# Linear attention, two networks and a router on one core: q and k laid out in both orders, weights in slabs, compact state

## The chip, the core and the metric

One core of a Trainium2 chip runs the whole program. Its engines work side by side and meet at semaphores: TensorE (PE; PEld is its weight load), VectorE (DVE), ScalarE (ACT), GpSimd (POOL) and SyncE (SP), which here only issues DMAs. The metric is the device time of one execution in microseconds (us), median over runs.

## The reference

q, k and v are [4, 8, 768, 64] (batch, heads, tokens, head size), f32.

```
gamma = 1.0 - 2.0 ** (-5.0 - arange(8));  scale = 1 / sqrt(64)
for t in range(768):                       # attention with a decaying state
    state = gamma * state + outer(k[t], v[t])          # per batch and head, 64 x 64
    y[t] = scale * q[t] @ state
x = y as [3072, 512]
h = x @ w_in;  g = max(h, 0) + alpha * min(h, 0);  x = g @ w_out      # 512 -> 2048 -> 512
xn, en = x and expert_emb divided by their norms
logits = xn @ en.T / tau;  e = argmax;  gate = softmax(logits)[e]     # 8 experts
out = gate * (max(x @ w1[e], 0) @ w2[e])                              # 512 -> 1024 -> 512
```

## The kernel before

**Chunks.** The 768 tokens of each batch are cut into 6 chunks of 128; one chunk c holds 4 x 128 = 512 tokens (`TB`). For every chunk there is an attention stage and a stage of the first network. Chunks 0, 1 and 5 are written out, 2 to 4 are a hardware loop. After chunk 5 the last router step builds a table of expert tiles (128 tokens each), and then the expert tiles run to the end.

**Attention** (`attention` of the tensor block) works in units, one per pair of heads `hp` (4 per chunk, unit number u = 4c + hp). A unit has these groups on TensorE, each over the 4 batches:
- `transposes` (L451): q and k, loaded with tokens on partitions, are transposed through PSUM into `qT` and `kT`; ScalarE copies them out (`copies`, L1076).
- scores (L467): `kT` by `qT`, 64 rows (one head) each, all batches of head 0, then all of head 1, into two banks. VectorE multiplies each bank by the decay mask (L752, two instructions) into `Am`.
- to state (L479): decayed k (`ks`) by v, a 128x128 block of both heads, of which VectorE takes the two 64x64 blocks of the diagonal into the state `St` (`move_state`, L739 and L741). `St` has 128 columns per batch, with zeros off the diagonal. There is none in the last chunk.
- from state (L492): `St` by `qTs` (q decayed by GpSimd, L1283), from chunk 1 on, and values (L496): v by `Am`, added in the same bank, 64 output partitions per head, heads alternating. ScalarE copies the result to `x_hi` (L1088), VectorE makes the rest `x_lo` (L758).

f32 matmuls appear as two instructions each, transposes as one. The decay of k is done by GpSimd and VectorE in parts (`key_decay`, L304).

**Router work of the chunk before** lies in units 0 and 1: row transposes (`router_transpose`, L511), each followed later by `router_logits` (L528).

**Network** (`mlp`): 16 blocks f of 128 hidden features. Hidden block f (`hidden`, L552) and down block f (`down`, L567) are 12 matmuls of 512 columns each, as every product is made of three (high by high, high by low, low by high). The order on TensorE is hidden 0, hidden 1, down 0, hidden 2, down 1 and so on. Between hidden f and down f lies a chain: VectorE's min (L770) and max (L775), ScalarE's cast (L1096), and the low part, by VectorE for f = 0 and 15 (`LO_ON_VECTOR`, L781), by GpSimd for the others (L1297). The transposes of the next chunk's unit 0 stand behind hidden 0, those of unit 1 before and behind the last down block. After it, VectorE and ScalarE copy the rows out (`rows_out`, L796 and L1109).

**Weights** of the first network are loaded in chunk 0 as 16 pieces (`load_w`), in turn a piece of w_in for two blocks and a piece of w_out for two blocks, and split into high (ScalarE, L1066) and low (VectorE, L726) while the stage runs (`split_w`, three ahead).

**Order** is written out by hand in one program per engine, with semaphores between them. SP issues all loads in one fixed order, each behind its waits. Semaphores are primed by GpSimd at the start (`prime`), and `due` adds the prime to a wait's value.

## Time and profile before

| | us |
|---|---|
| median of 3 runs (lowest, highest) | 1081.67 (1081.63, 1083.23) |
| the profiled execution, its own time | 1080.48 |
| its span, first to last instruction | 1078.8 |
| busy: TensorE, weight load, VectorE, ScalarE, GpSimd | 1029.1, 866.7, 460.3, 289.9, 233.3 |
| first scores; first hidden block of chunk 0 | 9.29; 31.93 |
| first chunk-1 scores; first expert tile's transposes | 122.49; 726.57 |

How to read it: an engine that is busy is not an engine that bounds. TensorE's matmuls are pipelined, and a group's time from its own start to the next group's start says what it costs. The chain that ended last says which engine's work set the end; the timeline says how long each group of instructions took and, in brackets, how long the engine had been idle and which instruction released it.

### The profile page before, as it was taken

Reading aid. Unit: us, or ns where it says so; the run is one execution under the profiler, and the core shown is the slowest. Engines: PE = TensorE matmul, PEld = TensorE weight load, DVE = VectorE, ACT = ScalarE, POOL = GpSimd, SP = SyncE. Lnnn points to the kernel's source line nnn. Section 1 sums busy time; section 2 is a strip of 40 time slices with the busy share of each in tenths; the row PEclk is TensorE's granted clock in tenths of the full one; section 3 lists DMA queues with packets and bytes.
Section 4 is the critical chain, followed back from the end, with each engine's and each line's share of the span. In section 5 each row is a group of like instructions: output and inputs, shape, how many; then the busy total and the mean of one; then the engine's idle time right before and its main releaser. Section 6 shows DMA issues by size and latency. Waiting matters only on the chain.

```text
span 1078.8 us, 16864 instructions
## 1 busy us (share of the span) xinstructions
PE 1029.1 (95%) x5532; PEld 866.7 (80%) x5533; DVE 460.3 (43%) x780; ACT 289.9 (27%) x464; POOL 233.3 (22%) x201
## 2 busy tenths in 40 slices
PE   6999999999999999999999999918999999999995
PEld 6888888889888988888888888817888888888884
DVE  4655464234522462236323442475246152333541
ACT  3322321123111311131112211323245252333541
POOL 2522113312332223322231123330001010000100
PEclk9999999999999999999999999958999999999998
DMA  9523121103100310013010401038337133332410
GB/s 226 136 98 89 30 59 30 40 1 89 29 29 10 73 44 20 20 29 88 1 40 22 170 15 39 1 127 282 120 110 265 41 129 119 116 117 78 150 58 28
DMA packets 107409, 85.40 MB, mean 79 GB/s; under 512 B 80792, under 2 KB 85016, under 8 KB 107362
## 3 DMA queue, kind: packets, MB, share of 16 engines
q1 hardware_dynamic: 98610, 63.75, 19.9%
q0 software_dynamic: 4576, 13.40, 3.3%
q10 hardware_dynamic: 4176, 7.63, 2.7%
q8 instruction: 28, 0.46, 0.2%
q14 instruction: 19, 0.16, 0.0%
HBM read 69.79 MB, written 15.76 MB: 79 GB/s over the span
## 4 chain that ended last, share of the span: by engine, by line
PE 91%; DVE 2%; DMA 2%; issue 1%; SPq 1%; ACT 1%; POOL 0%; ACTq 0%; DVEq 0%; POOLq 0%
PE bank L567 24%; PE bank L552 24%; PE bank L672 14%; PE bank L648 13%; PE bank L467 3%; PE bank L496 2%; PE bank L659 2%; PE bank L479 2%; PE bank L528 2%; PE bank L451 2%; PE bank L492 2%; PE bank L632 1%; PE bank L511 1%; DVE constants L944 1%; SPq L322 1%
## 5 line engine op out<-in xcount | busy, mean ns | idle before, releaser
L552 PE MATMUL bank<-activations_split,weights_split 128*128 128x512 f32 x1152 | 278.6, 391 | 0.0
L567 PE MATMUL bank<-weights_split,activations_split 128*128 128x512 f32 x1152 | 277.9, 390 | 0.6 <-DVE activations_split L781 0.5
L567 PEld LDWEIGHTS bank<-weights_split,activations_split 128*128 128x128 f32 x1152 | 215.6, 188 | 46.5 <-DVE activations_split L781 1.3
L552 PEld LDWEIGHTS bank<-activations_split,weights_split 128*128 128x128 f32 x1152 | 215.1, 188 | 45.2 <-issue 1.0
L1297 POOL TENSOR_TENSOR activations_split<-scratch,activations_split 128x512 fp32r<-128x512 f32 x84 | 108.4, 1291 | 355.8 <-ACT activations_split L1096 351.2
L770 DVE TENSOR_SCALAR scratch<-bank,alpha 128x512 f32<-128x512 f32 x96 | 72.0, 750 | 245.8 <-PE bank L552 245.8
L1096 ACT CAST activations_split<-scratch 128x512 fp32r<-128x512 f32 x96 | 59.8, 623 | 430.0 <-DVE scratch L775 430.0
L648 PE MATMUL bank<-weights_split,activations_split 128*128 x648 | 157.0, 398 | 1.8 <-DVE activations_split L991 1.8
L672 PE MATMUL bank<-weights_split,activations_split 128*128 x648 | 154.5, 394 | 2.2 <-DVE activations_split L1022 2.2
L648 PEld LDWEIGHTS bank<-weights_split,activations_split 128*128 128x128 f32 x648 | 121.4, 191 | 26.7 <-issue 2.2
L672 PEld LDWEIGHTS bank<-weights_split,activations_split 128*128 128x128 f32 x648 | 119.7, 188 | 26.4 <-issue 2.4
L1341 POOL DMA_INDIRECT out<-scratch,y_token x27 | 29.5, 1093 | 309.7 <-ACT scratch L1226 309.7
L1022 DVE TENSOR_TENSOR activations_split<-bank,activations_split 128x512 fp32r<-128x512 f32 x54 | 34.8, 687 | 118.1 <-ACT activations_split L1220 118.0
L1005 DVE TENSOR_TENSOR weights_split<-attention,weights_split 128x2048 f32 (+1 forms) x28 | 63.1, 2288 | 19.8 <-ACT weights_split L1190 19.8
L775 DVE SCALAR_TENSOR_TENSOR scratch<-bank,scratch 128x512 f32<-128x512 f32 x96 | 66.4, 692 | 3.3
L1190 ACT CAST weights_split<-attention 128x2048 f32 (+1 forms) x28 | 52.3, 1913 | 4.5 <-issue 2.8
L304 POOL TENSOR_SCALAR attention<-attention,constants 128x256 f32<-128x256 f32 x25 | 25.3, 1014 | 94.6 <-PE bank L479 78.5
L1226 ACT ACTIVATE scratch<-bank,rows 128x512 f32<-128x512 f32 x27 | 18.6, 688 | 99.0 <-PE bank L672 99.0
L752 DVE TENSOR_TENSOR attention<-bank,constants 128x512 f32<-128x512 f32 x48 | 30.9, 686 | 32.1 <-PE bank L467 32.0
L467 PE MATMUL bank<-attention 64*128 64x128 f32 x384 | 42.3, 291 | 2.4 <-ACT rows L1109 1.3
L467 PEld LDWEIGHTS bank<-attention 64*128 64x128 f32 x384 | 37.7, 193 | 5.3 <-issue 3.5
L998 DVE TENSOR_SCALAR constants<-bank 128x512 f32<-128x512 f32 x27 | 18.6, 691 | 54.1 <-PE bank L648 54.1
(134 smaller groups left out, 776.1 us busy)
## 6 DMA issues: line engine op xcount, KB each, us to landing
attention<-in_w SPq DMA_DIRECT2D x32, 1024.0 KB, 6.1
rows<-expert_rows ACTq DMA_DIRECT2D x27, 257.0 KB, 2.8
attention<-in_q SPq DMA_DIRECT2D x48, 128.0 KB, 2.7
attention<-in_k SPq DMA_DIRECT2D x48, 128.0 KB, 2.9
attention<-in_v SPq DMA_DIRECT2D x48, 128.0 KB, 2.8
rows<-in_w_in SPq DMA_DIRECT2D x7, 512.0 KB, 3.2
rows<-in_w_out SPq DMA_DIRECT2D x7, 512.0 KB, 3.3
expert_rows<-padrow SPq DMA_DIRECT2D x4, 257.0 KB, 5.1
```

What stands on the lines that cost most here:

```text
L467: last = mm(A_ps[hh][:, b, :], kT[rows, b, :], qT[rows, b, :], start=True, stop=True)
L552: last = mm(H_ps[f % 2][:, :], win[a][:, kc, f * P:(f + 1) * P], x[:, kc, :], start=(k == 0), stop=(k == 3 * KC - 1))
L567: last = mm(bank[j][:, :], x[f % 2][:, j * P:(j + 1) * P], wout[a][:, f, :], start=(f == 0 and n == 0), stop=(f == FB - 1 and n == 2))
L648: last = mm(EH_ps[half][:, :], x[tt % 2][:, kc * P:(kc + 1) * P], W[:, bass.ds(slot * HALF + a * EW + kc * F2 + half * 512, 512)], start=( ...
L672: last = mm(EY_ps[:, :], x[tt % 2][:, fc * P:(fc + 1) * P], W[:, bass.ds(slot * HALF + (2 + a) * EW + fc * DM, DM)], start=(k == 0), stop= ...
L770: ve.tensor_scalar(neg, H_ps[f % 2][:, :], 0.0, alpha_sb[:, f:f + 1], ALU.min, ALU.mult)\
L775: ve.scalar_tensor_tensor(g_sb[f % 2], H_ps[f % 2][:, :], 0.0, neg, ALU.max, ALU.add)\
L1005: ve.tensor_tensor(W[:, bass.ds(at_ + EW, CH)], raw[m], W[:, bass.ds(at_, CH)].bitcast(f32), ALU.subtract).then_inc(s_lo[m // HC], 1)
L1022: ve.tensor_tensor(eh_lo[tt % 2][:, half * 512:(half + 1) * 512], HT_ps[half][:, :], eh_hi[tt % 2][:, half * 512:(half + 1) * 512].bitcast ...
L1096: se.copy(g_hi[f % 2], g_sb[f % 2]).then_inc(s_gh, 1)
L1190: se.copy(W[:, bass.ds((e % 2) * HALF + raw_at(m), CH)], raw[m]).then_inc(s_hi[m // HC], 1)
L1297: gp.tensor_tensor(g_lo[f % 2], g_sb[f % 2], g_hi[f % 2].bitcast(f32), ALU.subtract)\
```

## The change

- The host lays q and k out with features on partitions (`qk`, both side by side), and k and v with tokens on partitions (`kv`), each load one DMA with rows of 2 or 4 KB. The transposes and their copies are gone. q and k of a unit are loaded by `load_qk`, the k for the state by `load_k`, v by `load_v`; v has four buffers.
- Scores alternate heads: for each batch head 0, then head 1. Both heads' banks are one tensor, and the mask is one VectorE instruction of 1024 columns.
- The state is compact (`St` has 64 columns per batch). From state is one 64x64 block per batch and head; to state is one block of 64 columns per batch and head, and VectorE updates it in one instruction.
- A unit's order is scores, from state, to state, values. The result bank alternates between two, and `x_low` of a unit runs behind the mask of the next.
- Key decay is one GpSimd instruction per unit, none on VectorE.
- Chunk 0: attention is scores and values alone. Its to-state groups stand behind down blocks 1, 4, 7 and 10 of its network (`SU_AT`), with VectorE's copy to the state at the end of the same f, and GpSimd's key decay of the next pair there too.
- Network weights come as 16 slabs, each with the w_in and w_out part of one block f; expert weights come as 4 pieces of 8 KB per partition. Most semaphores are no longer primed.

The core of the diff:

```diff
+            def scores(c, hp):
+                pe.wait_ge(s_qk_ld[hp % 2], due(s_qk_ld[hp % 2], 16 * (2 * c + hp // 2 + 1)))
+                if not (isinstance(u, int) and u == 0):
+                    pe.wait_ge(s_m, due(s_m, u))
+                for b in range(B):
                     for hh in range(2):
                         rows = slice(hh * D, (hh + 1) * D)
-                        for b in range(B):
-                            last = mm(A_ps[hh][:, b, :], kT[rows, b, :], qT[rows, b, :], start=True, stop=True)
+                        last = mm(A_ps[:, hh, b, :], kT[hp % 2][rows, b, :], qT[hp % 2][rows, b, :],
+                                  start=True, stop=True)
+                last.then_inc(s_A, 1)
+            def from_state(c, hp):
...
+                for b in range(B):
+                    for hh in range(2):
+                        rows = slice(hh * D, (hh + 1) * D)
+                        last = mm(Y_ps[hp % 2][rows, b, :], St[rows, hp, b, :], qTs[rows, b, :], start=(b == 0), stop=False)
+                last.then_inc(s_Yi, 1)
+            def to_state(c, hp, dst):
...
+                for b in range(B):
+                    for hh in range(2):
+                        cols = slice(hh * D, (hh + 1) * D)
+                        last = mm(dst[cols, b, :], ks[:, b, cols], v_sb[hp][:, b, cols], start=True, stop=True)
+                last.then_inc(s_SU, 1)
+            def attention(c, router_c):
+                for hp in range(HP):
+                    scores(c, hp)
+                    if hp < 2:
                         router_transpose(router_c, 2 * hp)
+                    from_state(c, hp)
                     if not is_last(c):
+                        pe.wait_ge(s_S, due(s_S, 4 * c + hp))
+                        to_state(c, hp, SU_ps)
+                    if hp < 2:
                         router_logits(router_c, 2 * hp)
                         router_transpose(router_c, 2 * hp + 1)
+                    values(c, hp)
+                    if hp < 2:
                         router_logits(router_c, 2 * hp + 1)
...
             def mlp(c, router_c=None):          # tensor block
                 hidden(c, 0)
-                if following is not None:
-                    transposes(following, 0)
                 for f in range(FB):
                     if f + 1 < FB:
                         hidden(c, f + 1)
-                    elif following is not None:
-                        transposes(following, 1, which=(0,))
                     down(c, f)
+                    if isinstance(c, int) and c == 0 and f in SU_AT:
+                        if SU_AT[f] >= 2:
+                            pe.wait_ge(s_S, due(s_S, SU_AT[f] - 1))
+                        to_state(0, SU_AT[f], SU0_ps[SU_AT[f] % 2])
...
             def mlp(c, router_c=None):          # vector block, at the end of each f
+                    if isinstance(c, int) and c == 0 and f in SU_AT:
+                        hp = SU_AT[f]
+                        dve.wait_ge(s_SU, due(s_SU, hp + 1))
+                        ve.tensor_copy(St[:, hp], SU0_ps[hp % 2]).then_inc(s_S, 1)
...
+            def attention(c):                   # gpsimd block
+                for hp in range(1, HP):
+                    query_decay(c, hp)
+                    if not is_last(c):
+                        key_decay(c, hp)
+    SU_AT = {1 + 3 * hp: hp for hp in range(HP)}
```

## Rows read from the trace of the kernel before

**Rows 1.** Page, part 4: the chain that ended last, by engine.

```profile
PE 91%; DVE 2%; DMA 2%; issue 1%; SPq 1%; ACT 1%; POOL 0%; ACTq 0%; DVEq 0%; POOLq 0%
```

**Rows 2.** Timeline, TensorE, chunk 1: start us, us, engine, line, operation, count.

```profile
122.49 1.71 PE L467 MATMUL bank<-attention 64*128 64x128 f32 x16 [0.36 <-DVE tau L916]
...
129.85 1.71 PE L467 MATMUL bank<-attention 64*128 64x128 f32 x16
...
138.03 1.71 PE L467 MATMUL bank<-attention 64*128 64x128 f32 x16
139.67 1.09 PE L451 MATMUL bank<-constants,attention 128*128 128x128 f32 x8
140.60 1.06 PE L479 MATMUL bank<-attention 128*128 128x128 f32 x8
141.50 1.06 PE L492 MATMUL bank<-attention 128*128 128x128 f32 x8
142.48 1.09 PE L496 MATMUL bank<-attention 128*64 128x128 f32 x16
143.51 1.71 PE L467 MATMUL bank<-attention 64*128 64x128 f32 x16
...
148.15 3.04 PE L552 MATMUL bank<-activations_split,weights_split 128*128 128x512 f32 x12
...
154.63 2.88 PE L567 MATMUL bank<-weights_split,activations_split 128*128 128x512 f32 x12
```

**Rows 3.** Timeline, TensorE, 138.30 to 138.40 us, then 138.92 to 139.02 us.

```profile
138.03 0.60 PE L467 MATMUL bank<-attention 64*128 64x128 f32 x3
...
138.59 0.60 PE L467 MATMUL bank<-attention 64*128 64x128 f32 x6
```

**Rows 4.** Timeline, TensorE, chunk 5: first scores, first hidden and down block.

```profile
585.44 1.68 PE L467 MATMUL bank<-attention 64*128 64x128 f32 x16 [0.33 <-ACT rows L1109]
...
608.95 5.74 PE L552 MATMUL bank<-activations_split,weights_split 128*128 128x512 f32 x24
614.92 3.01 PE L567 MATMUL bank<-weights_split,activations_split 128*128 128x512 f32 x12 [0.23 <-DVE activations_split L781]
```

**Rows 5.** Timeline, TensorE, last two down blocks, networks of chunks 1 and 5.

```profile
231.29 2.89 PE L567 MATMUL bank<-weights_split,activations_split 128*128 128x512 f32 x12
...
234.40 3.03 PE L567 MATMUL bank<-weights_split,activations_split 128*128 128x512 f32 x12
...
238.20 1.68 PE L467 MATMUL bank<-attention 64*128 64x128 f32 x16 [0.33 <-ACT rows L1109]
...
691.71 2.88 PE L567 MATMUL bank<-weights_split,activations_split 128*128 128x512 f32 x12
694.82 3.02 PE L567 MATMUL bank<-weights_split,activations_split 128*128 128x512 f32 x12 [0.23 <-DVE activations_split L781]
...
697.68 1.47 PE L522 MATMUL bank<-constants,rows 128*128 128x128 f32 x12
```

**Rows 6.** Timeline, one network block beside TensorE; then lines by form.

```profile
226.05 0.75 DVE L770 TENSOR_SCALAR scratch<-bank,alpha 128x512 f32<-128x512 f32 x1 [3.96 <-PE bank L552]
...
228.26 1.30 POOL L1297 TENSOR_TENSOR activations_split<-scratch,activations_split 128x512 fp32r<-128x512 f32 x1 [4.14 <-ACT activations_split L1096]
...
L739 DVE COPY attention<-bank 64x256 f32<-64x256 f32 x8 | 3.4, 423 | 2.5 <-PE bank L496 2.3
```

**Rows 7.** Timeline, start; windows (last: clock, DMA share, GB/s); DMA issues (us).

```profile
0.87 0.39 SPq L358 DMA_DIRECT2D constants<-in_consts  x1
...
6.68 1.94 PE L451 MATMUL bank<-constants,attention 128*128 128x128 f32 x8 [6.68 <-DMA attention<-in_k]
...
16.37 1.82 PE L496 MATMUL bank<-attention 128*64 128x128 f32 x16
...
31.93 3.03 PE L552 MATMUL bank<-activations_split,weights_split 128*128 128x512 f32 x12
...
14.00:16.00 2.00, 2.00 (x11) 2.00 (x10) 0.00 (x0) 1.73 (x3) 0.00 (x0) 1.00 1.02 319
...
rows<-in_w_in SPq DMA_DIRECT2D x7, 512.0 KB, 3.2
```

More of the change, by code:

```diff
@@ L442, in _ @@
             mm, tr = nc.tensor.matmul, nc.tensor.transpose
-            def transposes(c, hp, which=(0, 1)):
+            def scores(c, hp):
                 u = 4 * c + hp
-                pe.wait_ge(s_qk_ld[hp % 2], due(s_qk_ld[hp % 2], 64 * (2 * c + hp // 2 + 1)))
-                for n in which:
-                    dst, src = ((TQ_ps, q_sb), (TK_ps, k_sb))[n]
-                    pe.wait_ge(s_qk, due(s_qk, 2 * u - 1 + n if not isinstance(u, int) else max(2 * u - 1 + n, 0)))
-                    for b in range(B):
-                        last = tr(dst[:, b, :], src[hp % 2][:, b, :], ident)
-                    last.then_inc(s_T, 1)
@@ new lines, in to_state, with values @@
+            def to_state(c, hp, dst):
+                u = 4 * c + hp
+                pe.wait_ge(s_ks, due(s_ks, u + 1))
+                pe.wait_ge(s_v_ld[hp], due(s_v_ld[hp], 16 * (c + 1)))
+                for b in range(B):
[3 more added lines that the diff above has]
+                last.then_inc(s_SU, 1)
+            def values(c, hp, first=False):
+                u = 4 * c + hp
+                pe.wait_ge(s_m, due(s_m, u + 1))
+                pe.wait_ge(s_v_ld[hp], due(s_v_ld[hp], 16 * (c + 1)))
+                if first and hp >= 2:
+                    pe.wait_ge(s_xl, due(s_xl, u - 1))
+                for b in range(B):
+                    for hh in range(2):
+                        cols = slice(hh * D, (hh + 1) * D)
+                        last = mm(Y_ps[hp % 2][cols, b, :], v_sb[hp][:, b, cols], Am[:, hh, b, :],
+                                  start=first, stop=(first or b == B - 1))
+                last.then_inc(s_Y, 1)
@@ L493, in attention @@
-                    pe.wait_ge(s_m, due(s_m, 2 * u + 2))
-                    for b in range(B):
-                        for hh in range(2):
-                            last = mm(Y_ps[hh * D:(hh + 1) * D, b, :], v_sb[s][:, b, hh * D:(hh + 1) * D],
-                                      Am[hh][:, b, :], start=first, stop=(first or b == B - 1))
-                    last.then_inc(s_Y, 1)
-                    if router_c is not None and hp < 2:
+                    values(c, hp)
+                    if hp < 2:
@@ L591, in mlp @@
                         pe.wait_ge(s_rk, due(s_rk, router_c + 1))
-                if following is not None:
-                    transposes(following, 1, which=(1,))
+            for hp in range(HP):
+                scores(0, hp)
+                values(0, hp, first=True)
+            mlp(0)
             pe.wait_ge(s_const, due(s_const, 16))
-            transposes(0, 0)
-            attention(0, first=True)
-            mlp(0, following=1)
             pe.wait_ge(s_en, due(s_en, 1))
```

368 lines of the change are left out of this document (171 added, 197 removed).

## The prediction

> **What bounds the kernel now.** I read the chain that ended last first: TensorE holds 91% of it, nothing else more than 2% [rows 1]. So an edit is worth what it takes from TensorE's sequence of work, plus the places where TensorE waits. The timeline of TensorE gives both. From about 741 us to the end it runs the expert tiles, whose instructions the change leaves as they are (only the address of a weight block and the layout of its load change), so I count nothing there. What is left is the start, six attention stages and six network stages.
>
> **Attention, chunks 1 to 4.** Chunk 1 takes 25.66 us from its first scores to its first hidden block, in four units (pairs of heads) of 7.36, 8.18, 5.48 and 4.64 us; the first two carry router work, the middle two the transposes of q and k [rows 2]. Each unit changes in four ways.
> - Scores: 16 matmuls, 1.64 us, head 0 first and then head 1. At 138.3 us three of them are in flight, at 138.9 six [rows 3]: where the queue reaches head 1 while head 0 is unfinished, both run side by side. Alternated from the start that holds for all eight pairs. One pair of a group costs 0.11 us (1.64 us is 12 steps of 0.11 plus some 0.3 us of entry and exit), so eight pairs take 1.09 us: 0.55 us less.
> - Transposes (0.93 us in the third unit) go. Their ScalarE copies were beside TensorE.
> - From state: one 128x128 matmul per batch in two passes, 8 instructions in 0.98 us, becomes 16 of 64 rows and 64 columns. The trace has no 64x64 block. Nearest is the 128x64 group, 16 in 1.03 us with two column halves side by side [rows 2]: 1.02 us. Bounds: 0.6 us (half as long a step) and 1.9 us (no pair overlaps).
> - To state: 8 instructions in 0.90 us become 16 with 64 columns moved instead of 128. Bounds: 0.4 us from a pair step half that of the values group, 0.87 us if the step stays at 0.11 us. I take the half step, since the moved columns are what is halved: 0.57 us, or 0.71 with router work behind it. It has the array shape of the values group, which then loses its entry (0.96 instead of 1.03).
>
> Each change of array shape costs about 0.1 us of pause and 0.05 to 0.1 us in the first step (1.03 us for the values group against 8 steps of 0.11), and a router unit gets three more of them, 0.2 us together. The first unit loses 0.55 + 0.19 - 0.04 - 0.2 = 0.5 us: 6.87. The second comes to the same 6.87, the last two to 1.09 + 1.02 + 0.57 + 0.96 = 3.64. Sum 21.02, gain 4.64 per chunk, **18.6 us** for four.
>
> What could end later now? Values wait for the mask on VectorE: scores end at 1.2 us, the mask takes 1.3 (two instructions before, one now), so they may start at 2.55; TensorE arrives at 2.68. GpSimd gets the whole key decay in one instruction (before, half of it with VectorE), 1.3 us like its query decay of the same 512 columns: 2.6 us in a unit of 3.64. Both are just hidden; a key decay of 2 us would still fit, barely. SP issues a 512 KB load for a unit behind the scores two units earlier, over 7 us ahead, against 3.2 us for such a load [rows 7].
>
> The Trainium skill (TensorE: Matmul & The Clock Gate, "Wait — 56ns, not 53.3ns?") puts 62 ns of issue on each matmul in one decode setting. The sum by it would be 1062 us, as 16 small ones could not go under 1.0 us; the 16 of the values group at 1.03 us with both shape changes stand a little below that, at 55 ns each, and nothing here shows a faster run of them.
>
> **Chunk 5** has no state update: 23.51 us before [rows 4]. After: two router units of 6.15; two plain ones in which the values wait for the mask, 2.55 + 1.02 = 3.57. Sum 19.44, **gain 4.1 us**.
>
> **Transposes inside the network.** The eight behind hidden block 0 look like 0.95 us each time. But the first down block also waits for the chain VectorE, ScalarE, VectorE on hidden block 0. In chunk 1, with transposes, it starts 6.48 us after the network's start; in chunk 5, without, 5.97 us [rows 2, 4]. So the transposes hid most of that wait: 0.51 us each, five times, **2.6 us**. The four ahead of the last down block are worth nothing: it starts 3.11 us after the one before, with them (network of chunk 1) and without (chunk 5) [rows 5]. From the last down block to the next scores it is 3.80 us in rows 5, with four transposes and a wait of 0.33 us for ScalarE's rows copy. After, the scores write banks that no copy reads, and start when the block ends, as the row transposes of chunk 5 do, 2.86 us [rows 5], plus 0.1 for the shape: 0.85 us, four times. The first of the five boundaries keeps its embedding step; I give it 0.4. **3.8 us**.
>
> **State updates of the first chunk inside its network.** Four groups of 16, after down blocks 1, 4, 7 and 10. Each breaks a stream of 128x128: 0.71 + 0.1 + 0.1 = 0.93 us. There is a second price. VectorE's queue has, behind f = 1, a wait for this group and then the copy to the state; the min of f = 2 stands behind it. Hidden block 2 was done 2.7 us earlier, but its chain now starts only after the update: the update ends 0.1 us into hidden block 3, copy 0.42 us [rows 6], then min, max, cast and GpSimd's low part, which starts 2.21 us after the min and takes 1.30 [rows 6]. Down block 2 may start 0.1 + 0.46 + 2.21 + 1.30 + 0.06 = 4.1 us after hidden block 3 began, which itself ends after 2.85. **Stall 1.3 us**. The cover that hides this chain elsewhere is one block longer. It catches up before the next group. 4 x (0.93 + 1.3) = **8.9 us lost**; this is what moving the updates really costs.
>
> **Start.** The first hidden block starts at 31.93 us [rows 7]. Before it now: first load issued at 0.87, 512 KB with rows of 4 KB at 3.2 us, scores from 4.2 us (before: first transposes at 6.68). No transposes, copies or state groups; a unit is scores, mask, values, in series. At the start a pair step is twice as long (the values group at 16.37 us takes 1.82 us against 1.09 later [rows 2, 7]), though the clock column says 1.00: that is the lower level, 1.2 GHz. A unit takes 2.2 + 1.3 + 1.8 = 5.3 us at it, 3.5 at the higher. In the trace the steps shorten at about 17.8 us. Two slow units end at 14.8, a third between, the fourth at 3.5: the network starts at 23.4. Bounds: 21.8 (two fast) and, slow throughout with 2.5 us more for the first blocks, an effective 28. Loads: 4.7 MB before the fourth values group, at the 319 GB/s of 14 to 16 us [rows 7] about 15 us, so by 18 us; it is due at 21 or later; hidden. Priming of semaphores is no longer waited for, hidden anyway. **Gain 8.5 us** (3.9 to 10.1).
>
> **Sum**: 18.6 + 4.1 + 2.6 + 3.8 - 8.9 + 8.5 = 28.7 us. The profiled execution took 1080.48 us (span 1078.8): 1051.8. The median of the runs shown, 1081.67, lies 1.2 above it: **1053 us**.
>
> **Rivals.**
> - B, small groups keep the old step: to-state groups at 0.11 us a pair. 0.36 us x 20 = 7.2 us: 1060. For it: no row shows a shorter step at the high clock.
> - C, the low clock lasts through the start: 28 instead of 23.4: 1058. For it: TensorE idles 1.4 us of each unit there, more than before.
> - D, the from-state pairs run one after the other. Unlike every pair in the trace, its two heads use different row halves and write one bank; the scores write two banks, the values use all rows. Eight more steps of 0.11 us, 20 times: 17 us, 1070. The Trainium skill (TensorEngine Tiling (Array Packing), "Gotcha 1: PSUM Pressure") says that different row tiles cannot access one bank at the same time. Against it: the halves write different partitions, as the column halves of the values group do, and those run side by side.
> - E, the slower side: alternating costs a change of shape every time. Scores and from-state groups make 16 changes in 44 groups, 704 in all. Over 28.7/704 = 0.041 us each the change is slower than before; at the 0.1 us of a change between groups it loses 70 us against the forecast: about 1123. Against it: six in flight in rows 3.
> - F, TensorE's queue hides more: no stall behind the four updates (5.2) and 0.4 us more at each hidden block 0 (2.0): 1046. Against it: rows 4 and 5 for the second.
> - G, B, C and D together: 1082, no change.
>
> **Chances.** Forecast (1049 to 1057) 0.50, B 0.16, C 0.10, D 0.11, E 0.03, F 0.08, G 0.02. The range 1044 to 1066 leaves out D, E and G, 0.16. 0.2% (2.2 us) is about what a measurement tells from no change. Faster: all but E and G, 0.95; same 0.02; slower 0.03.
>
> **What would show it.** Timeline of TensorE: scores groups near 1.1 us, from-state near 1.0 (1.9: D), to-state 0.6 (0.9: B); plain units of 3.6 to 3.8 us; chunk 2 from scores to network in 21 us; the first down block 5.97 us into the network, the last 3.11 behind its neighbour. In the first network down blocks 2, 5, 8 and 11 start over 4 us after the hidden block ahead of them began, with VectorE's or GpSimd's low part as releaser. First hidden block near 23 us. If chunks 1 to 4 take more than 23 us, an engine beside TensorE (GpSimd's decays first) has become the bound and the forecast is wrong; if down block 2 waits for nothing, my reading of VectorE's queue is.

## The result, and the profile after

The changed kernel takes **1053.8 us** (median of 4 runs, 1050.88 to 1055.7) against 1082.41 for the kernel before (4 runs, 1081.63 to 1083.23): ratio 0.9733, 95% interval 0.9709 to 0.9758, some 28.6 us less. The forecast was 1053. The profiled execution took 1053.86 us with a span of 1052.1, against 1080.48 and 1078.8. Lines of the changed kernel: scores L475, from state L492, to state L502, values L514, row transposes L543, logits L560, hidden L584, down L593, first x transposes of an expert tile L658, expert up and down blocks L674 and L698; mask L767 (VectorE), low part L1304 and key decay L1279 (GpSimd).

First the page's chain by engine, which answers to [rows 1].

```profile
PE 85%; DVE 5%; issue 4%; DMA 2%; POOL 1%; ACT 1%; SPq 1%; ACTq 0%; DVEq 0%; POOLq 0%
```

TensorE's share falls from 91 to 85%; it still sets the time. The waits of TensorE (line, releaser: us in total, times, longest) say where others have come in:

```profile
PE bank L514 <- DVE attention L767: 6.0, 6, 1.4
...
PE bank L593 <- POOL activations_split L1304: 3.9, 4, 1.0
```

The line of L1304 is new and is the stall that the prediction charged to the moved updates: 4 times, 1.0 us at most. That of L767 is the mask in chunks 0 and 5, where no to-state group stands between scores and values.

The timeline of TensorE in chunk 1 (start us, us, then count; idle time in brackets) answers to [rows 2]:

```profile
121.14 1.16 PE L475 MATMUL bank<-attention 64*128 64x128 f32 x16 [0.36 <-DVE tau L934]
...
134.75 1.16 PE L475 MATMUL bank<-attention 64*128 64x128 f32 x16
135.84 1.09 PE L492 MATMUL bank<-attention 64*64 64x128 f32 x16
136.86 0.69 PE L502 MATMUL bank<-attention 128*64 128x64 f32 x16
137.37 1.05 PE L514 MATMUL bank<-attention 128*64 128x128 f32 x16
...
141.95 5.74 PE L584 MATMUL bank<-activations_split,weights_split 128*128 128x512 f32 x24
147.92 3.02 PE L593 MATMUL bank<-weights_split,activations_split 128*128 128x512 f32 x12 [0.23 <-DVE activations_split L797]
150.78 2.88 PE L584 MATMUL bank<-activations_split,weights_split 128*128 128x512 f32 x12
```

From start to start: scores 1.09 us (1.64 before), from state 1.02, to state 0.51, values 0.98 (the next scores start at 138.35, the network at 141.95). A plain unit takes 3.60 us, the stage 20.81 instead of 25.66, and the first down block starts 5.97 us into the network instead of 6.48.

The same view of the end of that network and of chunk 5 answers to [rows 4, 5]:

```profile
224.72 2.88 PE L593 MATMUL bank<-weights_split,activations_split 128*128 128x512 f32 x12
227.83 3.04 PE L593 MATMUL bank<-weights_split,activations_split 128*128 128x512 f32 x12 [0.23 <-DVE activations_split L797]
230.79 1.16 PE L475 MATMUL bank<-attention 64*128 64x128 f32 x16
...
559.85 1.16 PE L475 MATMUL bank<-attention 64*128 64x128 f32 x16
...
579.26 5.75 PE L584 MATMUL bank<-activations_split,weights_split 128*128 128x512 f32 x24
```

The last down block still starts 3.11 us after its neighbour, now with an idle 0.23 us in place of the transposes; from it to the next scores it is 2.96 us instead of 3.80.

And the start and the first network on TensorE (the start answers to [rows 7]; the trace before has no group of updates in the network):

```profile
4.16 2.08 PE L475 MATMUL bank<-attention 64*128 64x128 f32 x16 [4.16 <-DMA attention<-in_qk]
...
22.83 2.36 PE L584 MATMUL bank<-activations_split,weights_split 128*128 128x512 f32 x9
...
29.36 3.02 PE L593 MATMUL bank<-weights_split,activations_split 128*128 128x512 f32 x12 [0.22 <-DVE activations_split L797]
...
37.74 0.69 PE L502 MATMUL bank<-attention 128*64 128x64 f32 x16
38.36 3.02 PE L584 MATMUL bank<-activations_split,weights_split 128*128 128x512 f32 x12
42.34 3.01 PE L593 MATMUL bank<-weights_split,activations_split 128*128 128x512 f32 x12 [0.97 <-POOL activations_split L1304]
```

The ledger of the two profiled executions, each stage from its start on TensorE to the next one's:

| stretch | before | after | gain | predicted |
|---|---|---|---|---|
| start to first hidden block | 31.93 | 22.83 | 9.1 | 8.5 |
| first network to chunk 1's scores | 90.56 | 98.31 | -7.75 | -8.0 (-8.9 + 0.5 + 0.4) |
| attention, chunks 1 to 4 | 25.66 first | 20.81 first | 19.5 | 18.6 |
| networks, chunks 1 to 4 | 90.05 first | 88.84 first | 4.7 | 5.4 (4 x 0.51 + 4 x 0.85) |
| attention, chunk 5 | 23.51 | 19.41 | 4.1 | 4.1 |
| last network and router, to the first expert tile | 117.62 | 117.56 | 0.06 | 0 |
| expert tiles to the end | 352.23 | 355.28 | -3.05 | 0 |
| sum | | | 26.7 | 28.7 |

The last but one row is what the prediction did not have. The instructions there are the same. The windows of the trace after (us from the span's start, length, busy and count per engine, clock, DMA share, GB/s) show a lower clock at two places:

```profile
710.50:713.00 2.50, 2.50 (x11) 2.30 (x12) 0.72 (x2) 1.18 (x2) 0.00 (x0) 0.50 0.89 364
...
1034.50:1037.50 3.00, 3.00 (x7) 2.40 (x8) 0.90 (x2) 0.19 (x1) 0.00 (x0) 0.50 0.23 88
```

0.50 is 1.2 GHz, 1.00 is 2.4; between the two places it reads 1.00. Timeline of the two blocks that fall in them, after:

```profile
711.97 6.44 PE L674 MATMUL bank<-weights_split,activations_split 128*128 x24
718.24 0.60 PE L658 MATMUL bank<-constants,rows 128*128 128x128 f32 x4
...
1034.43 7.27 PE L698 MATMUL bank<-weights_split,activations_split 128*128 x24 [2.18 <-DVE activations_split L1040]
```

and the same blocks before:

```profile
740.95 5.72 PE L648 MATMUL bank<-weights_split,activations_split 128*128 x24
746.51 0.60 PE L632 MATMUL bank<-constants,rows 128*128 128x128 f32 x4
...
1062.69 5.72 PE L672 MATMUL bank<-weights_split,activations_split 128*128 x24 [2.17 <-DVE activations_split L1022]
```

The first block takes 6.27 us to the next instruction instead of 5.56, the eight transposes ahead of it (start 710.35) 1.62 instead of 0.85; the last tile's last down block, from its start to the end of the span, 17.68 us instead of 16.12. Together that is the 3.05. The size belongs to this execution: in the control run below, which is the same kernel, the expert part took 355.31 us with only one such stretch among the tiles (at 710.6); there another 1.4 us came from the second tile, whose rows landed later (14.97 us from the first tile's start to the group of eight constant transposes (L685), 13.53 here and before).

### The profile page after: what moved, and what is told of

Read it like the earlier page. It is cut to its first block, busy times and chain, and to the rows that moved or that the text cites. A ratio compares the mean times of both kernels' runs of the same rounds, so it can differ in the third digit from the quotient of the medians.

```text
span 1052.1 us, 16781 instructions
## 1 busy us (share of the span) xinstructions
PE 996.7 (95%) x5660; PEld 823.7 (78%) x5661; DVE 441.1 (42%) x720; ACT 264.4 (25%) x416; POOL 224.0 (21%) x192
## 4 chain that ended last, share of the span: by engine, by line
PE 85%; DVE 5%; issue 4%; DMA 2%; POOL 1%; ACT 1%; SPq 1%; ACTq 0%; DVEq 0%; POOLq 0%
PE bank L593 22%; PE bank L584 22%; PE bank L698 14%; PE bank L674 14%; PE bank L475 2%; PE bank L685 2%; PE bank L514 2%; PE bank L560 2%; PE bank L492 2%; PE bank L658 1%; PE bank L543 1%; DVE constants L962 1%; DVE scratch L786 1%; PE bank L502 1%; DVE scratch L791 1%
## 5 line engine op out<-in xcount | busy, mean ns | idle before, releaser
L593 PE MATMUL bank<-weights_split,activations_split 128*128 128x512 f32 x1152 | 279.0, 391 | 6.7 <-POOL activations_split L1304 3.9
L584 PE MATMUL bank<-activations_split,weights_split 128*128 128x512 f32 x1152 | 278.1, 391 | 0.2 <-DVE activations_split L756 0.2
L593 PEld LDWEIGHTS bank<-weights_split,activations_split 128*128 128x128 f32 x1152 | 215.0, 188 | 57.8 <-DVE activations_split L797 7.2
L584 PEld LDWEIGHTS bank<-activations_split,weights_split 128*128 128x128 f32 x1152 | 215.0, 188 | 46.2 <-issue 1.0
L1304 POOL TENSOR_TENSOR activations_split<-scratch,activations_split 128x512 fp32r<-128x512 f32 x84 | 108.5, 1292 | 345.0 <-ACT activations_split L1101 345.0
L674 PE MATMUL bank<-weights_split,activations_split 128*128 x648 | 156.8, 398 | 1.8 <-DVE activations_split L1009 1.8
L698 PE MATMUL bank<-weights_split,activations_split 128*128 x648 | 156.1, 397 | 2.2 <-DVE activations_split L1040 2.2
L674 PEld LDWEIGHTS bank<-weights_split,activations_split 128*128 128x128 f32 x648 | 121.4, 191 | 26.7 <-issue 2.2
L698 PEld LDWEIGHTS bank<-weights_split,activations_split 128*128 128x128 f32 x648 | 120.8, 190 | 26.9 <-issue 2.4
L1023 DVE TENSOR_TENSOR weights_split<-attention,weights_split 128x2048 f32 (+1 forms) x28 | 63.1, 2288 | 18.6 <-ACT weights_split L1192 18.6
L767 DVE TENSOR_TENSOR attention<-bank,constants 128x1024 f32<-128x1024 f32 x24 | 29.4, 1225 | 69.0 <-PE bank L475 63.8
L1288 POOL TENSOR_TENSOR attention<-attention,constants 128x512 f32<-128x512 f32 x20 | 26.5, 1326 | 97.5 <-PE bank L492 97.5
L1228 ACT ACTIVATE scratch<-bank,rows 128x512 f32<-128x512 f32 x27 | 18.6, 688 | 100.9 <-PE bank L698 100.9
L1016 DVE TENSOR_SCALAR constants<-bank 128x512 f32<-128x512 f32 x27 | 18.6, 690 | 54.4 <-PE bank L674 54.4
L1222 ACT CAST activations_split<-bank 128x512 fp32r<-128x512 f32 x54 | 29.1, 590 | 36.3 <-issue 31.9
L475 PE MATMUL bank<-attention 64*128 64x128 f32 x384 | 30.6, 304 | 4.5 <-DMA attention<-in_qk 4.2
```

The costliest lines, as they stand in the source:

```text
L475: last = mm(A_ps[:, hh, b, :], kT[hp % 2][rows, b, :], qT[hp % 2][rows, b, :], start=True, stop=True)
L584: last = mm(H_ps[f % 2][:, :], win(a, kc, f), x[:, kc, :], start=(k == 0), stop=(k == 3 * KC - 1))
L593: last = mm(bank[j][:, :], x[f % 2][:, j * P:(j + 1) * P], wout(a, f), start=(f == 0 and n == 0), stop=(f == FB - 1 and n == 2))
L674: last = mm(EH_ps[half][:, :], x[tt % 2][:, kc * P:(kc + 1) * P], W[:, bass.ds(slot * HALF + w1_at(kc, a) + half * 512, 512)], start=(k == ...
L698: last = mm(EY_ps[:, :], x[tt % 2][:, fc * P:(fc + 1) * P], W[:, bass.ds(slot * HALF + w2_at(fc, a), DM)], start=(k == 0), stop=(k == 3 * ...
L1023: ve.tensor_tensor(W[:, bass.ds(at_ + CH, CH)], raw[m], W[:, bass.ds(at_, CH)].bitcast(f32), ALU.subtract).then_inc(s_lo[m // HC], 1)
```

## The experiments

Times are medians, and ratios are to the kernel before, which ran beside them: at 1084.07 us beside the control, the head order, the late copy and the updates in attention, at 1083.45 beside the two fillers, the late copy and decay and the extra matmuls, and at 1084.84 beside the last two. Executions of one kernel differ by 2 to 8 us here, so small differences are read from the traces, one execution of each. At the start the clock column shows 1.00 in every trace; where this text says that the low clock ended, it means the point from which the matmul steps are short.

### Control: the changed kernel again

No edit.

> The changed kernel again, as the reference for the runs beside it: 1053.8 us, between 1050.9 and 1055.7. From the first scores to the first expert tile's row transposes the instructions should stand where they stood (first scores of chunk 1 at 121.1 us, first expert tile at 696.8 us, within 0.3 us). If the spread of 5 us between executions comes from where low-clock stretches fall among the expert tiles, the trace shows them there and nowhere else.

Measured: 1053.85 us (1051.59 to 1055.25), ratio 0.9718 (0.9698 to 0.9738). The low clock ended at 10.9 us instead of 17.1; hidden block 0 began at 20.77, but waited 0.73 and 0.77 us for VectorE's low part of x, so that chunk 1 started at 120.60, 0.5 earlier than in the first profile (within 0.3 was expected). Of the 2.1 us by which the network started earlier, 1.5 were given back in this execution: ScalarE's cast of the next slab, in front of its work on x, waited for the load until 20.84. As for the spread, the low stretch at 710 came again and the one at 1034 did not, but the expert part took as long, so low-clock stretches are not the whole of it.

### Head order put back

```diff
-                for b in range(B):
-                    for hh in range(2):
+                for hh in range(2):
+                    for b in range(B):
```

in scores and in from state.

> Scores and from-state groups issue all of head 0, then all of head 1, as the scores did before; all else as in the changed kernel. Theory (two heads in different row halves run side by side when they alternate): scores groups go from 1.09 back to about 1.64 us (24 of them, three at the low clock for twice as much: 14 to 15 us) and from-state groups from 1.02 to about 1.5 us (20: 9 us), as the second head starts only when the queue reaches it four steps before the first head's end. Sum about 23 us slower than the changed kernel: 1077. Rival (the alternation did nothing and the groups are shorter for another reason, such as the two banks being one tensor): 1054. Rival (only the scores, which write two banks, can run side by side): 1068, and from-state groups unchanged.

Measured: 1079.51 us (1077.8 to 1081.55), ratio 0.9956 (0.9939 to 0.9972): no more than 0.4% under the kernel before, where 1077 was expected. Its timeline of TensorE, at the start and in the third unit of chunk 1:

```profile
23.29 3.09 PE L475 MATMUL bank<-attention 64*128 64x128 f32 x16
...
143.89 1.71 PE L475 MATMUL bank<-attention 64*128 64x128 f32 x16
145.53 1.58 PE L492 MATMUL bank<-attention 64*64 64x128 f32 x16
147.04 0.69 PE L502 MATMUL bank<-attention 128*64 128x64 f32 x16
```

Scores go back to 1.64 us and from state to 1.51; to state (0.51) and values stay. The stage takes 24.95 us instead of 20.81. The order of two loops makes 4.14 us in each of four stages, 3.4 in chunk 5 (22.80 against 19.41), and 7.6 at the start (first down block 36.39 against 28.80 in the control), which is more than the four scores groups explain (3.09 us against 2.08 at the low clock, 4 us together), as the low clock now lasts to 31.4 us. Without alternation the change is worth 4.6 us instead of 30. That does not make the 26 us between them alternation's share of the gain over the kernel before: there from state took 0.98 us as 128x128 blocks, so of the 0.49 us that alternation takes from each of 20 such groups, some 10 us in all, nearly everything only pays for their new form.

How the overlap comes about is seen in a group of from state, TensorE's timeline of 145.90 to 145.95 us in head order:

```profile
145.69 0.49 PE L492 MATMUL bank<-attention 64*64 64x128 f32 x3
```

and of 136.35 to 136.38 us in the changed kernel:

```profile
136.11 0.49 PE L492 MATMUL bank<-attention 64*64 64x128 f32 x6
```

Three matmuls are in flight together there, or six, each time over 0.49 us. One of them lasts 0.27 us in both, so both step by 0.11 us ((0.49 - 0.27) / 2); in alternation two start at each step. In head order only the middle of the group does that (five are in flight at 146.25, from 146.02 on), which makes 12 steps of 0.11 us out of 16.

From state in alternation puts two row halves into one bank side by side: 1.02 us against 1.51. The Trainium skill (TensorEngine Tiling (Array Packing), "Gotcha 1: PSUM Pressure") says that different row tiles cannot access one bank simultaneously. This pair of runs disagrees, where they write different partitions.

### VectorE's copy to the state one block later

```diff
-                    if isinstance(c, int) and c == 0 and f in SU_AT:
-                        hp = SU_AT[f]
+                    if isinstance(c, int) and c == 0 and f - 1 in SU_AT:
+                        hp = SU_AT[f - 1]
```

> In chunk 0 VectorE's copy of a state update moves from the end of f = 1, 4, 7, 10 to behind the max of the next f. Theory (the copy's wait holds back the min of the next block and so costs TensorE a stall behind each of the four updates): down blocks 2, 5, 8 and 11 start 2.85 us after the hidden block ahead of them began instead of 3.98, 1.13 us x 4 = 4.5 us less: 1049.3. Rival (the stall is GpSimd's, whose key decay stands ahead of its low part): the stall stays, 1053.8.

Measured: 1050.57 us (1048.72 to 1052.93), ratio 0.9695 (0.9675 to 0.9715). The wait of the down block falls from 0.97 to 0.47 us, not to nothing. The first network (first down block to chunk 1's scores) takes 88.76 us instead of 91.78. The reason is in the timelines of GpSimd and of VectorE in this kernel:

```profile
38.94 1.95 POOL L1279 TENSOR_TENSOR attention<-attention,constants 128x512 f32<-128x512 f32 x1 [4.28 <-PE bank L593]
```

```profile
38.76 1.23 DVE L751 TENSOR_TENSOR weights_split<-rows,weights_split 128x1024 fp32r<-128x1024 f32 x1 [1.64 <-ACT weights_split L1083]
```

and of GpSimd in the changed kernel:

```profile
38.61 1.04 POOL L1279 TENSOR_TENSOR attention<-attention,constants 128x512 f32<-128x512 f32 x1 [4.25 <-PE bank L593]
```

The key decay (L1279), in front of the low part on GpSimd, takes 1.95 us with the late copy and 1.04 in the changed kernel. With the late copy it ends 0.90 us after VectorE's split does, as if it had begun there. With the copy out of the way, the decay was next in line; the next run tests that. The medians of this kernel and the control (1050.57 and 1053.85) have overlapping ranges, so it is the rows that show the 3.0 us.

### Copy and key decay one block later

```diff
-                    if first and f in SU_AT and SU_AT[f] + 1 < HP:
-                        key_decay(0, SU_AT[f] + 1)
+                    if first and f - 1 in SU_AT and SU_AT[f - 1] + 1 < HP:
+                        key_decay(0, SU_AT[f - 1] + 1)
```

with the edit above.

> In chunk 0 both VectorE's copy of a state update and GpSimd's key decay of the next pair move behind the max and the low part of the next f. With the copy alone moved, down block 2 still waited 0.6 us, with the low part behind a key decay of 1.95 us. Theory (the stall behind an update has two holders in turn, first VectorE's copy, then GpSimd's key decay): the stall is gone, down blocks 2, 5, 8 and 11 start 2.85 us after the hidden block ahead of them, 1.13 us x 4 = 4.5 us less than the changed kernel, 1.9 less than with the copy alone: 1049, first scores of chunk 1 at 116.6. Rival (what is left is VectorE's split of weights beside it): the remaining 0.6 us stay.

Measured: 1048.72 us (1045.72 to 1050.5), ratio 0.9665 (0.9639 to 0.969). Timeline of TensorE:

```profile
39.93 3.02 PE L584 MATMUL bank<-activations_split,weights_split 128*128 128x512 f32 x12
42.78 2.88 PE L593 MATMUL bank<-weights_split,activations_split 128*128 128x512 f32 x12
```

No idle time is left: 2.85 us from the hidden block to the down block instead of 3.98. The network takes 86.62 us, 5.16 less than 91.78, which is 1.29 per update. That is the stall, forecast at 1.3: 1.13 us of waiting, and 0.13 more for the down block behind the wait, which takes 2.85 us to the next instead of 2.72. Chunk 1 began at 117.67 us and not at the expected 116.6; here the clock stood at 0.50 from 25.8 to 29.3 us.

### Updates back in chunk 0's attention

```diff
             for hp in range(HP):
                 scores(0, hp)
+                if hp:
+                    first_state(hp - 1)
                 values(0, hp, first=True)
+            first_state(HP - 1)
```

with all four key decays ahead of the network, the copies behind the masks, the loads of k and of the constants moved up, and other banks for the updates.

> In chunk 0 the four state updates move out of the network: each stands behind the scores of the next unit, where TensorE waits for the mask, the fourth behind the last values group; k and the constants are loaded earlier for it. Theory (in the network each update costs 0.9 us of its own and 1.1 us of stall, in the attention stage three of four are hidden behind the mask): 8.1 us saved in the network, 0.7 us for the fourth update and up to 1 us for later loads given back: 1047.4, between 1046 and 1049. Rival (the loads pushed behind k and the constants, or VectorE's four more copies, hold up the start by as much as is saved): first hidden block at 28 us or later and 1053 or more.

Measured: 1048.36 us (1046.63 to 1048.48), ratio 0.9664 (0.9646 to 0.9683). Timeline of TensorE at the start:

```profile
17.15 0.69 PE L503 MATMUL bank<-attention 128*64 128x64 f32 x16 [1.51 <-POOL attention L1290]
...
23.76 5.75 PE L585 MATMUL bank<-activations_split,weights_split 128*128 128x512 f32 x24
```

The update groups stand in the time in which TensorE waited for the mask (1.33 us a unit); the second of them itself waited 1.51 us, for GpSimd's key decay. The network starts at 23.76 us against 22.83. The network itself takes 83.32 us. The four updates inside it had cost 91.78 - 83.32 = 8.5 us (predicted 8.9): 5.16 stall and 3.3 of their own, 0.83 each (predicted 0.93). Chunk 1 starts 8.0 us earlier than in the first profile. The medians show 5.5 of it; in the profiled execution the expert tiles took 356.42 us, 1.1 more than in the first. The moved updates are the one part of the change that is a loss.

### Transposes put back behind hidden block 0, and ahead of the last down block

```diff
                 hidden(c, 0)
+                filler(8)
```

> Eight 128x128 f32 transposes of the identity, read by nobody, stand behind hidden block 0 of all six networks, where the kernel before had the next chunk's transposes. Theory (they lie mostly inside the wait of down block 0 for its chain): from a network's start to its first down block 6.48 us instead of 5.97, 0.5 us a network, 3 us in all: 1057. Rival (transposes cost what they take wherever they stand): 0.95 us a network, 5.7 us: 1059.5. The start-to-down-block distance in the timeline decides between them, as the total varies by 2 us from one execution to the next.

```diff
+                    if f == FB - 1:
+                        filler(4)
                     down(c, f)
```

> Four such transposes stand ahead of the last down block of all six networks. Theory (they lie wholly inside the wait of that block for its chain): the last down block starts 3.11 us after the one before, as without them; total unchanged, 1053.8. Rival (0.39 us for the group and 0.13 us for the return to 512 columns): 0.5 us a network, 3.1 us: 1057.

`filler(n)` is n transposes of a constant into a free bank, in all six networks; for it TensorE also waits for the constants ahead of the first network. Measured: 1056.75 us (1053.96 to 1058.58), ratio 0.9751 (0.9728 to 0.9773), and 1055.35 us (1053.03 to 1056.95), ratio 0.9737 (0.9714 to 0.976). Timeline of TensorE, the first of the two:

```profile
142.53 3.02 PE L584 MATMUL bank<-activations_split,weights_split 128*128 128x512 f32 x12
145.39 1.04 PE L601 MATMUL bank<-constants 128*128 128x128 f32 x8
...
149.01 2.88 PE L593 MATMUL bank<-weights_split,activations_split 128*128 128x512 f32 x12
151.73 2.88 PE L584 MATMUL bank<-activations_split,weights_split 128*128 128x512 f32 x12
```

and the second:

```profile
225.15 2.88 PE L593 MATMUL bank<-weights_split,activations_split 128*128 128x512 f32 x12
227.87 0.60 PE L601 MATMUL bank<-constants 128*128 128x128 f32 x4
228.26 3.04 PE L593 MATMUL bank<-weights_split,activations_split 128*128 128x512 f32 x12
```

Eight transposes of 0.79 us delay the first down block by 0.51 (6.48 us from 142.53 to 149.01, against 5.97). But the network is only 0.37 us longer (89.23 against 88.84 in chunk 1, 0.37 on average of four): with them the down block follows without a pause and takes 2.72 us to the next block (149.01 to 151.73), without them it follows a pause of 0.23 and takes 2.86 (147.92 to 150.78). Four ahead of the last one are free (3.11 us, and 88.85 us for the network as without). The medians alone could not have told the second from nothing at this spread; the rows do. So the prediction's reading of rows 2, 4 and 5 holds for when the down blocks start, and is 0.14 us too high for what the first transposes cost.

### Keeping TensorE busy ahead of the expert tiles

```diff
             mm(CNT_ps, ones, seen[:, :, B], start=True, stop=True).then_inc(s_cnt, 1)
+            for i in range(36):
+                mm(bank[2][:, :], x_hi[:, 0, 0:P], x_hi[:, 0, :], start=True, stop=True)
```

> 36 matmuls of 512 columns, read by nobody, stand behind the last count of the router, where TensorE waits 12.5 us for the first expert rows. Theory (the low clock there and the 3.4 us of low clock at 710 us and at the end are what the expert part loses, and come from TensorE's idle time ahead): the granted clock is 1.0 when the first expert tile starts, its first blocks take 5.5 instead of 7.4 us, and the second tile's do not fall back: 1.5 to 3.4 us less, 1051.5. The lower figure holds if the second tile's rows, which land at 708.4 us, set its start. Rival (the matmuls end after the rows have landed, or the clock falls anyhow): 1053.8 or more.

Measured: 1056.72 us (1052.51 to 1057.57), ratio 0.9742 (0.9721 to 0.9762): not faster, the theory failed. Windows of this kernel:

```profile
690.00:700.00 10.00, 6.65 (x31) 5.07 (x30) 6.95 (x8) 0.59 (x1) 1.78 (x3) 1.00 0.65 209
700.50:703.00 2.50, 2.50 (x7) 1.96 (x6) 0.72 (x2) 1.90 (x1) 0.54 (x1) 0.50 1.12 293
```

The extra matmuls (684.23 to 695.2) are followed by the higher clock, 1.00 by 690. But TensorE then stands idle for 1.55 and 1.80 us around the first rows, and the clock is at 0.50 again from 700.0 to 703.4, where the first up block runs: it takes 7.34 us against 7.36 without (8.10 in the control). The low stretch in the second tile came too (710.2 to 713.6).

### The expert weights' first splits moved into the last network

The two traces had one more thing in common that the change did not touch. After the last down block VectorE takes the squares of the rows for the router, four instructions of one form. Timeline of VectorE, changed kernel:

```profile
667.46 4.00 DVE L962 CUSTOM_DVE_ANT_0 constants<-rows 128x512 f32<-128x512 f32 x1
...
671.64 4.76 DVE L962 CUSTOM_DVE_ANT_0 constants<-rows 128x512 f32<-128x512 f32 x1 [0.17 <-DVE ss L962]
...
676.58 0.69 DVE L962 CUSTOM_DVE_ANT_0 constants<-rows 128x512 f32<-128x512 f32 x1 [0.17 <-DVE ss L962]
```

and GpSimd beside it, in two windows so that the two instructions stand apart:

```profile
666.34 4.57 POOL L1344 TENSOR_TENSOR weights_split<-attention,weights_split 128x2048 fp32r<-128x2048 f32 x1 [6.04 <-ACT weights_split L1157]
...
670.87 4.98 POOL L1344 TENSOR_TENSOR weights_split<-attention,weights_split 128x2048 fp32r<-128x2048 f32 x1
```

The first square ends at 671.46, 0.55 us after the first split (670.91); the second at 676.40, 0.55 after the second split (675.85). So each square of 0.69 us looks held until GpSimd is done. The kernel before has the same rows (squares of 4.02 and 4.75 us). The edit moves ScalarE's and GpSimd's work on these two pieces into the last network, where VectorE works mostly from PSUM:

```diff
+                    if is_last(c) and f in (8, 10):
+                        split_raw((f - 8) // 2)
...
+                    if is_last(c) and f in (11, 13):
+                        m = (f - 11) // 2
+                        pool.wait_ge(s_phi, due(s_phi, m + 1))
+                        gp.tensor_tensor(W[:, raw_at(m) + CH:raw_at(m) + 2 * CH], raw[m],
+                                         W[:, raw_at(m):raw_at(m) + CH].bitcast(f32), ALU.subtract).then_inc(s_plP, 1)
```

and takes both away behind it. On the changed kernel alone:

> The changed kernel as it is (state updates in chunk 0's network), and only the expert weight pieces' high and low parts moved into the last network. Theory: as in the run beside it, 7.4 us less than the changed kernel's 1053.8: 1046.4, with the squares at 0.7 us each. Rival: 1053.8, with the squares as long as before, or with late down blocks in the last network.

And together with the updates back in chunk 0's attention:

> The version with the state updates back in the attention stages, and the high and low parts of the first two expert weight pieces made inside the last network (ScalarE's at the eighth and tenth hidden block, GpSimd's behind its own low parts at the eleventh and thirteenth), where before they are made beside the router. Theory: VectorE's first two squares of the router chain take 4.0 and 4.8 us instead of the 0.7 us of the others only because GpSimd's two subtractions of 128x2048 (9.5 us each) run beside them; so the squares fall to 0.7 us, the first expert rows come 7.4 us earlier after the last down block, and the median falls from 1048.4 to about 1041. Rival: the chain is set by something else, or GpSimd's longer queue in the last network delays its down blocks by as much: 1048.4, unchanged.

(The two splits take 9.5 us together, not each, as the second of these texts has it.) Measured: 1045.77 us (1043.31 to 1051.02), ratio 0.9631 (0.9613 to 0.9649), and **1041.27 us** (1037.43 to 1041.81), ratio 0.9579 (0.9557 to 0.9601), with 1046.4 and 1041 expected. The second is the fastest version of this study, 43.6 us under the kernel before and 12.5 under the changed one. Its timelines, VectorE:

```profile
659.82 0.68 DVE L973 CUSTOM_DVE_ANT_0 constants<-rows 128x512 f32<-128x512 f32 x1
```

and TensorE (GpSimd's two splits ran at 636.32 and 647.19 us there):

```profile
657.52 3.02 PE L594 MATMUL bank<-weights_split,activations_split 128*128 128x512 f32 x12 [0.23 <-DVE activations_split L812]
...
681.92 1.09 PE L665 MATMUL bank<-constants,rows 128*128 128x128 f32 x4 [12.03 <-DMA rows<-expert_rows]
```

All four squares take 0.7 us. From the last down block to the first expert tile it is 24.40 us instead of 31.67 (665.15 to 696.82): 7.3 less, 7.4 expected. ScalarE's casts were moved along, but that is not where it comes from: its copy of the rows starts 2.37 us behind the start of the last down block instead of 2.74, and the two squares alone are shorter by 7.4. No down block waits for the longer queue of GpSimd: from the last network's start to its last down block it is 85.89 us in both kernels. The wait for the router's result (8.4 us before L566 in the changed kernel) is down to 1.8. In both profiled executions the expert tiles took longer than in the first (356.65 and 357.68 us against 355.28); that the gain stays is said by the medians, 8.1 us below the control and 7.1 below the updates in attention.

## Why the prediction was right

The mechanisms held, but for two terms, the transposes in the network (mis-sized) and the expert tiles (taken as nothing). Term by term, by its own steps:

- **Scores alternating** (1.09 us a group): 1.09. Rival E, a pause at each alternation, is out by the same row; the head-order run shows the price of not alternating.
- **From state** (1.02 us taken, 0.6 to 1.9 allowed): 1.02. Rival D, no pair side by side, would have made it about 1.9, and the two starts at each step of 0.11 us rule it out. Head order gave 1.51 and not 1.9 because there, too, four pairs overlap; the step of a 64x64 block is 0.11 us, as the prediction took it.
- **To state** (0.57 or 0.71 us, for a step half as long): 0.51 and 0.62. Rival B, the old step of 0.11 us, is out. The 62 ns of issue per matmul, which the prediction weighed, is not seen: 16 instructions in 0.51 to 0.62 us are 32 to 39 ns each. Against the values group (same 128x64 blocks, 128 columns moved, 0.98 to 1.03 us), the halved moving columns halve the step.
- **Units**: 3.60 against 3.64, router units 6.80 against 6.87: 0.9 us more gain over four chunks than forecast. Chunk 5: 19.41 against 19.44. The two waits that were only just hidden (mask, GpSimd's decays) stayed hidden; the key decay, taken as 1.3 us, was 1.04.
- **Transposes in the network**: nothing ahead of the last down block, as the filler run shows. Behind hidden block 0 the 0.51 us each were too much: 0.51 is the delay of the first down block, but 0.14 comes back, as the block took 2.72 us behind the transposes and takes 2.86 behind the pause that is now there. So 0.37 each, and with 0.84 at the boundary (2.96 us against 3.80, as forecast) 1.21 for each of chunks 1 to 4, where 1.36 was forecast: 4.7 to 4.8 us and not 5.4.
- **Updates in the first network**: 8.5 us against 8.9, split as predicted (0.83 + 1.29 against 0.93 + 1.3). Rival F, no stall, is out. (0.71 + 0.1 + 0.1 is 0.91, not 0.93; and rival B's 0.36 us a group stands beside bounds that differ by 0.30, so B was 1059 rather than 1060. Neither matters.) One thing was missing in the reading: behind the copy on VectorE stands a second obstacle, GpSimd's key decay, which takes 1.95 us when it meets VectorE's weight split. It takes 1.04 us as long as the late copy keeps that split away from it, and showed once the copy was moved.
- **Start**: 22.83 against 23.4, the low clock ended at 17.1 us in this execution. In the nine other executions read it ended between 10.9 and 17.3 us with alternation, and at 31.4 in head order. Rival C did not come, but half of it exists: in two of the nine the clock fell back for some us at 25 us, around which hidden block 0 waited for its low part of x. Some of the gain was taken back at once: the first down block came 6.53 us after hidden block 0, not 5.97, 0.25 of it a wait for the low part of x.
- **Expert tiles** (nothing): 3.05 us lost, the step that failed. The work is unchanged, but its clock was taken as unchanged too, and two short stretches at 1.2 GHz, at 710 and at 1034 us, were not in the one trace before. They need not come with the change: in the run with fillers behind hidden block 0, which has all of the change, the clock stood at 1.00 from 707.9 to 1045.9 us, and the expert part took 352.96 us, against 355.28 here and 352.23 before; with the late copy it was 352.83. What decides whether they come, and whether they are rarer in the kernel before, is open.

The profiled execution came out 2 us above the 1051.8 that the sum gave for it: +0.6 at the start, +0.9 in attention and +0.25 in the first network against -0.7 in the other networks and -3.05 in the expert tiles. The forecast of 1053 had 1.2 us more than the sum, the distance from the profiled execution to the median before; now the two are equal (1053.86 and 1053.8), which leaves 0.8. That the forecast came so near is in part luck: the offset of 1.2 us covered over half of an error of 2 us, and in that the gains beyond the forecast (1.75 us) covered part of the losses (3.75).

## What to carry to other kernels

Order small matmuls so that consecutive ones use different parts of the array, and give each only the columns it needs. Alternation costs a swap of two loops, and here the changed kernel is 26 us slower without it; cutting a 128x128 block into 64x64 ones, as from state does, gains nothing by itself (0.98 us before, 1.02 in alternation, 1.51 without). Before work is moved behind another stage's instructions, list what stands behind it in every engine's queue: four updates of 0.6 us cost 2.1 each in the network, and far less in a stage where TensorE was waiting anyway. And look at instructions of one form with unlike durations on the chain that ends last; two squares of 4 us beside two of 0.7 were worth more than most parts of this change.

## What the hardware showed that was not expected

- VectorE and GpSimd hold each other up for whole instructions, both ways. A square of 0.69 us took 4.00 and 4.76 beside GpSimd's split, and a key decay of 1.04 us took 1.95 and 1.99 beside VectorE's split, each ending a nearly fixed time after the other's end. VectorE's instructions that read PSUM (min and max at 0.75 and 0.69 us, copy at 0.42) were not held. The Trainium skill (SBUF — State Buffer, "SBUF: two separate sides") describes such an exclusive lock, for VectorE instructions with two SBUF inputs against GpSimd; these traces agree.
- In alternation two 64-row halves write one PSUM bank side by side, to different partitions: 16 blocks of 64x64 in 1.02 us, 1.51 in head order, six in flight where head order has three.
- 11 us of matmuls issued ahead of a stage were followed by the higher clock (1.00 from 689.7 us), but after idle stretches of 1.55 and 1.80 us it was at 0.50 again, 4.8 us after the last of them. Whether the idle time did it was not tested.
- In head order the low clock lasted to 31.4 us, in alternation to 17.3 at most, though TensorE's idle times between the groups are the same 1.3 us. Why is open.
